# Moving the load of the third w2 buffer behind the last chunk's stores and the third block's gather

## What was changed

In SyncE's program the load of `w2t` moves behind the last chunk's `store_y` and `store_rows`, and it waits for one thing more: that the rows of block 2 have landed in `xs` (`xs_in[2]`). Nothing else is changed.

```diff
             e3 = early_expert(2)
             load_w1(e3, 0)
-            sp.wait_ge(g2_ok, NJ * NC)
-            load_w2t(e3)
             sp.wait_ge(y1_ok, 1)
             store_y(NC - 1)
             store_rows(NC - 1)
+            sp.wait_ge(g2_ok, NJ * NC)
+            sp.wait_ge(xs_in[2], 16)
+            load_w2t(e3)
             sp.wait_ge(lowest, LSTEPS)
             e4 = early_expert(EARLY)
             sp.wait_ge(bh_ok, 4)
             load_w1(e4, 1)
```

## What the kernel has to compute

```python
def reference(q, k, v, moe, moe2):
    x = windowed_attention(q, k, v)          # (4, 8, 576, 64) -> x: 2304 x 512
    h = x @ w_in                             # 512 -> 2048
    x = (h * tanh(softplus(h))) @ w_out      # 2048 -> 512
    do_compute = (x @ w_skip) > 0
    xc = x[do_compute]
    e_idx = argmax(xc @ w_gate)              # one of 8 experts for each token
    gate_w = softmax(xc @ w_gate)[e_idx]
    for e in range(8):                       # w1[e]: 512 x 1024, w2[e]: 1024 x 512
        y[e_idx == e] = gate_w * (relu(xc @ w1[e]) @ w2[e])
    out[do_compute] = xc + y                 # rows that are skipped keep x
```

## The kernel as it stood

| what | value |
|---|---|
| time, median of 3 runs | 714.66 us |
| the profiled execution's own time | 717.35 us |
| its span | 715.7 us |
| granted TensorE clock, mean | 0.983 of full speed |
| TensorE busy with matmuls | 684.7 us, 96% |
| VectorE / ScalarE / GpSimd busy | 68% / 50% / 36% |
| chain that ended last, by engine | PE 79%, DVE 8%, DMA 5%, issue 3%, ACT 2% |
| load of w1 for block 2 issued | 547.82 us |
| load of `w2t` issued | 548.30 us |
| stores of the last chunk to `out` issued | from 548.91 us, over 6.58 us |
| stores of the last chunk to `y_rows` issued | from 555.67 us, over 2.38 us |
| gather of block 2's rows issued | 557.79 us |
| load of w1 for block 3 issued | 563.73 us |

### Its profile

One profiled execution on the slowest core, in us unless ns is written; L12 is line 12 of the kernel. 1 busy time (PEld: TensorE's weight loads), 2 busy tenths in 40 slices (PEclk: granted clock), 3 DMA queues, 4 the chain that ended last, 5 costly groups with the idle time before them and its releaser, 6 DMA issues.

```text
span 715.7 us, 13644 instructions
## 1 busy us (share of the span) xinstructions
PE 684.7 (96%) x4958; PEld 605.9 (85%) x4958; DVE 488.9 (68%) x940; ACT 357.6 (50%) x784; POOL 255.2 (36%) x231
## 2 busy tenths in 40 slices
PE   6898999989999999999999999999999799999995
PEld 5776888879989889888889988987988699899894
DVE  5797767855785786786686687679589545455452
ACT  5546565544565556555555555554554233353440
POOL 5312433442444352444244435345544232121221
PEclk9899999998999999999999999999999999999998
DMA  9734231161236134115114214102637989999940
GB/s 285 233 101 131 49 93 38 38 97 37 58 85 126 38 54 117 38 44 127 38 38 110 61 38 97 38 1 50 244 120 259 318 302 349 353 350 351 345 176 2
DMA packets 62834, 97.16 MB, mean 136 GB/s; under 512 B 23014, under 2 KB 27110, under 8 KB 62768
## 3 DMA queue, kind: packets, MB, share of 16 engines
q1 hardware_dynamic: 59152, 91.01, 42.1%
q0 software_dynamic: 3168, 4.51, 2.2%
q10 hardware_dynamic: 448, 0.79, 0.4%
HBM read 84.97 MB, written 13.73 MB: 138 GB/s over the span
## 4 chain that ended last, share of the span: by engine, by line
PE 79%; DVE 8%; DMA 5%; issue 3%; ACT 2%; POOL 1%; SPq 1%; POOLq 0%; DVEq 0%; ACTq 0%
PE Y L627 22%; PE H L608 16%; PE H L720 10%; PE OB L738 10%; PE PTB L608 8%; PE SB_ L573 4%; PE OB L592 2%; PE MB L668 2%; PE SB_ L581 2%; DMA tokens_of_experts<-tok_i,slot 1%; DMA xs<-y_rows,blk_tok 1%; DVE a_sb L1140 1%; DVE u_sb L1120 1%; PE Y L641 1%; PE MB L656 1%
## 5 line engine op out<-in xcount | busy, mean ns | idle before, releaser
L1551 POOL TENSOR_TENSOR q_sb<-n_sb,r_sb 128x512 f32<-128x512 f32 x72 | 94.4, 1311 | 292.1 <-DVE a_sb L1140 161.4
L627 PE MATMUL Y<-wout_hi,g_hi 128*128 128x512 f32 x272 | 111.6, 410 | 3.2 <-ACT g_hi L884 3.0
L608 PE MATMUL H<-x_hi,win_hi 128*128 128x256 f32 x384 | 112.7, 294 | 1.9 <-DVE x_lo L1074 1.9
L608 PE MATMUL H<-x_hi,win_lo 128*128 128x256 f32 x384 | 109.1, 284 | 0.0
L608 PE MATMUL H<-x_lo,win_hi 128*128 128x256 f32 x384 | 109.1, 284 | 0.0
L627 PE MATMUL Y<-wout_lo,g_hi 128*128 128x512 f32 x272 | 107.3, 394 | 0.0
L1557 POOL TENSOR_TENSOR g_lo<-g_sb,g_hi 128x512 fp32r<-128x512 f32 x68 | 88.6, 1303 | 2.4 <-ACT g_hi L884 1.7
L720 PEld LDWEIGHTS H<-xT,w 128*128 128x128 f32 x768 | 87.6, 192 | 1.0
L720 PE MATMUL H<-xT,w 128*128 128x128 f32 x768 | 88.0, 275 | 0.0
L1120 DVE TENSOR_SCALAR u_sb<-e_sb 128x512 f32<-128x512 f32 x72 | 34.3, 477 | 75.0 <-ACT e_sb L869 74.3
L884 ACT CAST g_hi<-g_sb 128x512 fp32r<-128x512 f32 x68 | 42.1, 619 | 76.7 <-DVE g_sb L1153 76.3
(11 more groups left out here) (205 smaller groups left out, 1403.3 us busy)
## 6 DMA issues: line engine op xcount, KB each, us to landing
w<-moe_w SPq DMA_DIRECT2D x23, 2048.0 KB, 10.3
kT<-k_T SPq DMA_DIRECT2D x32, 256.0 KB, 3.3
vw<-v_w SPq DMA_DIRECT2D x32, 256.0 KB, 3.1
y_rows<-ytile SPq DMA_DIRECT2D x36, 128.2 KB, 7.4
out_rows<-ytile SPq DMA_DIRECT2D x36, 128.0 KB, 3.7
win<-moe_w_in SPq DMA_DIRECT2D x8, 512.0 KB, 8.0
qbd<-q_T SPq DMA_DIRECT2D x64, 64.0 KB, 2.6
wout<-moe_w_out SPq DMA_DIRECT2D x8, 512.0 KB, 8.4
```

What stands on the lines that cost most here:

```text
L608: last = nc.tensor.matmul(HM3[J % 3][:, f, :], wt[:, j, d, f * P:(f + 1) * P], xt[:, c % 2, d, :], start=(n == 0), stop=(n == 3 * DB - 1))
L627: last = nc.tensor.matmul(Y[t][:, :], gt[:, J % 2, lo:lo + P], wt[:, 2 * j + f, :], start=(j == 0 and f == 0 and wt is wout_hi and gt is g ...
L1551: nc.gpsimd.tensor_tensor(q_sb[:, :], n_sb[:, J % 2, :], r_sb[:, J % 2, :], ALU.mult).then_inc(q_ok, 1)
```

## Measured

About level: a run takes 0.35% less time than it did.

| | before | changed |
|---|---|---|
| time, median of 18 runs each | 714.27 us (711.01 to 716.92) | 711.98 us (708.69 to 717.91) |
| ratio, 95% interval | | 0.9965 (0.9948 to 0.9982) |
| span of the profiled execution | 715.7 us | 711.5 us |
| last slots ready (VectorE's L1212, L1213 after) | 557.46 us | 553.38 us |
| from there to the end of the span | 158.24 us | 158.12 us |

The change makes the kernel faster: the medians are 2.3 us apart, and the ratio is 0.35% under one. The two traces do not show it where one looks first. The last line that places tokens, `slot<-slotf,slotb` on VectorE, is a good mark: the change acts only around it and behind it. Up to that mark the changed kernel was 4.1 us ahead, and behind it 0.1 us.

What follows compares the result with a forecast made beforehand. The prediction took TensorE to bound the kernel where the change acts, but for its wait for block 2's gather. 714.7 us less 5 for wait and clock, plus 0.8 for lost slack, gave 710.5 us, range 709.2 to 713.4.

Steps and rivals of the forecast that it cites:

- Step 1: TensorE's wait before block 2's transposes: gives back 3 to 3.9 us, plus most of 1.5 us of clock.
- Step 2: Block 2's second product: w2t lands after some 10 us, just holds; costs 0.5 to 1 us with block 3's gather.
- Step 3: Block 3's gather: its slack shrinks; counted in the same 0.5 to 1 us as w2t's lateness.
- Step 4: Block 2's gather lands at 567 us, w2t at 582; TensorE waits 1.7 us, loses clock: 717.5 us; slower chance 0.09.

## Looking back

### Why the prediction was right in direction and range, and too high in its gain

The forecast was 710.5 us, 4.2 us under before, from 709.2 to 713.4. Measured were 711.98 us and 2.3 us; two further comparisons gave 0.18% and 0.25% less than before, 1.3 and 1.8 us. Below, "the slots" is the last instruction that places tokens (`slot<-slotf,slotb` on VectorE), just ahead of block 2's gather, and `w2t` is block 2's raw w2 matrix, 2 MB, whose load the change moves.

**The main cause of the gain.** 2 MB of weights no longer stand ahead of the last chunk's stores, lists and gathers. From 4 to 6 us behind the slots the DMA engines' mean busy share (1 is full) is 1.05 to 1.08 in all four traces with the order of before, and 0.07, 0.09 and 0.32 in the three of the changed kernel. The kernel before waits in one of two places: 3.9 us for block 2's gather (one trace of three) or 4.7 and 6.0 us for block 3's (two of three). The changed kernel waits in neither, and 3.7 to 3.9 us in a third place. From the slots to the end, before takes 158.2, 160.0 and 160.6 us, on average 159.6 us; the changed kernel takes 158.1, 157.9 and 158.5 us, on average 158.2 us. The difference of 1.4 us stands against measured gains of 1.3 to 2.3 us. It rests on three traces of each kernel: how often the kernel before runs in which of its two ways is not known better than that.

**What was luck.** The forecast added up the fall of one wait against a small new one. By the trace that it was made from, the first gave back 5.5 us and the second took 5.5 us, so that nothing was left (158.2 against 158.1 us behind the slots). The gain came from a third wait, for block 3's gather, which the forecast did not have. That the time fell inside the range is in part luck.

**Step 1, the 3.9 us wait for block 2's gather goes away: right.** None of three traces of the changed kernel has it (0.18 us at most). The gather was not issued sooner, as the forecast had it: 0.1 to 1.0 us behind the slots, against 0.3 us behind to 0.8 us ahead of them in the kernel before. But it landed sooner, 5.0 to 5.9 us after its issue at most, in the kernel before 9.65 us in the trace with the wait. With the wait for the rows added but the stores not moved, it landed after 3.6 us or less. With 1 MB of weights issued together with the gather, TensorE's wait was 3.5 us again.

**Step 2, w2t lands some 10 us after its issue and this just holds: the landing was right, the deadline wrong.** It was issued 6.1 us behind the slots, as forecast, and there 10.8 us later. The forecast asked only when the first quarter of the matrix would be split, 1.04 and 1.22 us after landing, and that did just hold: the quarter was ready near 572.5 us and TensorE's idle time began at 572.8 us. But the product also needs the low part of the hidden rows, and ScalarE and VectorE make that behind all four quarters, 4.63 us of VectorE's time. This term was put at 0.5 to 1 us together with block 3's gather. It measured 3.9 us of waiting and 1.6 us of slow clock (twelve matmuls in 4.36 in place of 2.78 us), 5.5 us: all that step 1 had given back. With the hidden rows made between the second and the third quarter, the wait was 1.2 and 0.5 us, the clock did not fall, and the kernel took 0.8% and 0.7% less than before. The same reordering without the change took 0.2% more than before (interval 0 to 0.4%): it is worth something only where the matrix comes late.

**Step 3, block 3's gather only loses slack: the wrong sign.** It gained slack. Its list is fetched when the last token scatters have landed, 14.1 to 14.8 us behind the slots in the kernel before, and 7.7 to 8.7 us in the changed kernel; the gather is issued at 15.8 to 15.9 in place of 19.6 to 20.5 us. The late product of block 2 is not what hides it: with the hidden rows made earlier, TensorE comes to block 3's rows 22.5 to 23.7 us behind the slots in place of 27.2 to 27.9 us, and still does not wait. Since block 2's gather was late in the one trace that the forecast had, it hid this wait, which stands behind it and shows where block 2's gather is in time. The forecast started from the median time of before, 714.7 us, and took off what that one trace showed; the wait for block 3's gather, in two of three traces, was put at nothing. Against the trace of the forecast these two took 1.8 and 2.4 us more behind the slots, on average of the three 1.4 us, and this is what the gain is made of, as far as the traces show it.

**Step 4, the way to the slower side: not taken.** It had the gather landing as late as before, because of the stores beside it, and w2t later still. The stores beside it cost the gather 1 to 2 us (4.4 to 5.9 us in six traces with the changed order, one of 3.6 us without them), not 6. Its other half, a wait behind a late w2t with a loss of clock, did come, at 3.9 us rather than 1.7 us.

**What stays open.** Why block 2's gather is late in some executions is not shown. Where w2t, or half of it, was issued ahead of the gather, TensorE waited for it in four traces of six: before, before with the hidden rows made earlier, and the two kernels with half of w2t early. In these four the gather was issued 0.3 to 0.8 us behind the slots, in the two others (before, twice) 0.2 and 0.8 us ahead of them. The same four are those in which it was issued latest behind the first of the last chunk's stores to `y_rows`, 2.1 to 2.6 us against 1.6 and 1.0 us; which of the two counts was not tried. Where w2t was not issued ahead of it, the gather was in time in all eight traces, from 1.2 us ahead of the slots to 1.0 us behind. The moment itself follows the fetch of block 2's list, which was issued 5.1 to 7.6 us ahead of the slots. The Trainium skill, page "DMA: Bandwidth & Descriptors", section "Queues, rings and completion order", says that each DMA engine takes turns between queues, packet by packet. By that rule a gather need not wait for all that SyncE has queued; the traces agree so far that the gather was in time in two of four executions in which the whole of w2t was queued ahead of it, and no run here shows the turns themselves.

### What to carry to other kernels

A transfer that is moved out of another's way comes later itself, so look up everything that the engines do between its landing and the first instruction that needs it, in their program order, not only the work on the first piece of it. Where a stage has several waits in a row, the first can hide the second: take more than one trace of the kernel before the sum is made. When two traces are compared, measure from a mark just ahead of the change; here 4.1 of 4.2 us of difference lay in front of it.

### What was not expected of the hardware

- One program has two shapes: three traces of the kernel before had the wait at block 2 once and at block 3 twice, with 158.2 against 160.0 and 160.6 us from the last placed tokens to the end.
- A gather of 128 rows landed within 3.6 us with neither weights nor stores beside it, within 4.4 to 5.9 us beside the last of 1 MB of stores, and in 9.65 us behind weights and stores. In the kernel before, half a microsecond in the moment of its issue went with the difference between in time and 4 us late.
- Idle times of TensorE of 2.6 us (ahead of block 4's rows, with the stores moved but the wait left out), 3.9 us and 4.7 us were each followed by matmuls at 0.50 of full clock, in some traces only some 1 us after work had begun again. Those of 1.1 to 1.6 us, six in five traces, were followed by matmuls at 1.00.
